# Row flags from the maxima and a one-instruction divisor in the attention stage of a fused attention and mixture-of-experts kernel

## The diff under test

For three steps at a time VectorE now makes, out of the maxima, a divisor of 2^100 for a row without a match (0 for the others) and the added value of 1/768 (0 for the others), in two instructions placed after the third maximum. When the sums are there, one instruction adds 1e-9 to them and takes the larger of that and the flagged divisor, and the reciprocal of it is the weight. The product that made the weight on VectorE and the operation that made the added value on GpSimd are gone; GpSimd's normalisation now waits for the flags and the reciprocal. The mask bits come from an instruction with two tensor inputs, the second being the flip column broadcast along the row, in place of one that takes the column as a scalar per partition.

```diff
--- before.py
+++ after.py
@@ -12,6 +12,7 @@
 P = 128
 BANK = 512
 BIG = 2.0 ** 40
+HUGE = 2.0 ** 100
 
 
 def build(nc, qT, kT, v, proj, domain_probs, w1, w2, w_in, w_out, identity, flip, gate_dram, out):
@@ -59,7 +60,7 @@
             at(i + (4.1, 3.66, 4.24)[i % HQ], "normalise", i)
         for i in range(0, STEPS, HQ):
             at(i + 3.42, "invert", i)
-            at(i + 4.04, "weigh", i)
+            at(i + 2.75, "flag_rows", i)
         for i in range(0, STEPS, 2):
             for n in range(3):
                 u = i // 2 * 3 + n
@@ -199,10 +200,12 @@
         proj_ops = sb("proj_ops", [P, 4, PC], F32R)
         row_negmax = sb("row_negmax", [P, STEPS])
         row_sum = sb("row_sum", [P, STEPS])
-        row_inverse = sb("row_inverse", [P, STEPS])
+        row_divisor = sb("row_divisor", [P, STEPS])
         row_weight = sb("row_weight", [P, STEPS])
         row_even = sb("row_even", [P, STEPS])
         kq_scale = sb("kq_scale", [P, 1])
+        huge = sb("huge", [P, HQ])
+        uniform = sb("uniform", [P, HQ])
         p_raw = sb("p_raw", [P, TT, EXPERTS])
         p_sum = sb("p_sum", [P, TT])
         p_inverse = sb("p_inverse", [P, TT])
@@ -253,7 +256,7 @@
         mask_bits_done = semaphore("mask_bits_done")
         negmax_done = semaphore("negmax_done")
         sums_inverted = semaphore("sums_inverted")
-        weights_done = semaphore("weights_done")
+        rows_flagged = semaphore("rows_flagged")
         turned_low = semaphore("turned_low")
         assembled = semaphore("assembled")
         hidden_low = semaphore("hidden_low")
@@ -282,7 +285,6 @@
         k_scaled = semaphore("k_scaled")
         kq_low_done = semaphore("kq_low_done")
         mask_rows_done = semaphore("mask_rows_done")
-        even_done = semaphore("even_done")
         normed = semaphore("normed")
         x_low_done = semaphore("x_low_done")
         v_low_done = semaphore("v_low_done")
@@ -453,7 +455,7 @@
                 if stage == "project":
                     h, half = key
                     if (h, half) == (0, 0):
-                        e.wait_ge(setup_done, 8)
+                        e.wait_ge(setup_done, 10)
                     if h == 0:
                         e.wait_ge(first_k_bottom, half + 1)
                         e.wait_ge(first_k_low, half + 1)
@@ -579,14 +581,19 @@
             def invert_rows(i):
                 rows = slice(i, i + HQ)
                 e.wait_ge(exp_done, i + HQ)
-                e.tensor_scalar(row_inverse[:, rows], row_sum[:, rows], 1e-9, None, ALU.add).then_inc(sums_inverted, 1)
+
+                e.wait_ge(rows_flagged, 2 * (i // HQ) + 1)
+                e.scalar_tensor_tensor(out=row_divisor[:, rows], in0=row_sum[:, rows], scalar=1e-9, in1=row_divisor[:, rows],
+                                       op0=ALU.add, op1=ALU.max).then_inc(sums_inverted, 1)
                 e.wait_ge(sums_inverted, 2 * (i // HQ) + 1)
-                e.reciprocal(row_inverse[:, rows], row_inverse[:, rows]).then_inc(sums_inverted, 1)
+                e.reciprocal(row_weight[:, rows], row_divisor[:, rows]).then_inc(sums_inverted, 1)
 
             e.memset(proj_ops[:].bitcast(F32), 0.0).then_inc(setup_done, 1)
             e.memset(half_col[:], 0.5).then_inc(setup_done, 1)
             e.memset(kq_scale[TOP, :], SCALE).then_inc(setup_done, 1)
             e.memset(kq_scale[BOTTOM, :], 1.0).then_inc(setup_done, 1)
+            e.memset(huge[:], HUGE).then_inc(setup_done, 1)
+            e.memset(uniform[:], 1.0 / S).then_inc(setup_done, 1)
             for stage, key in ORDER:
                 if stage == "first_operands":
                     half = key[0]
@@ -606,7 +613,7 @@
                             hi, lo = (proj_ops[:, 2 * side + n, at].rearrange("p (c b) -> p c b", c=2) for n in range(2))
                             raw = proj_raw[:].unsqueeze(1).to_broadcast([P, 2, BITS])
                             e.tensor_copy(hi, raw).then_inc(setup_done, 1)
-                            e.wait_ge(setup_done, 5 + 2 * side)
+                            e.wait_ge(setup_done, 7 + 2 * side)
                             e.tensor_tensor(lo, raw, hi.bitcast(F32), ALU.subtract).then_inc(setup_done, 1)
                         e.wait_ge(first_q_high, 1)
                         e.tensor_tensor(q_ops[BOTTOM, 0, cols], raw_q[BOTTOM], q_ops[BOTTOM, 0, cols].bitcast(F32),
@@ -636,8 +643,9 @@
                         e.wait_ge(flips_loaded, 16)
                     if scores_before(h) and half == 0:
                         e.wait_ge(scored, scores_before(h))
-                    e.tensor_scalar(qm_ops[D:D + PC, h % OPS, columns(half)], turn_psum(("project", key))[0:PC, 0:HALF],
-                                    0.0, flips[0:PC, :], ALU.is_gt, ALU.not_equal).then_inc(mask_bits_done, 1)
+                    e.scalar_tensor_tensor(out=qm_ops[D:D + PC, h % OPS, columns(half)], in0=turn_psum(("project", key))[0:PC, 0:HALF],
+                                           scalar=0.0, in1=flips[0:PC, :].to_broadcast([PC, HALF]), op0=ALU.is_gt,
+                                           op1=ALU.not_equal).then_inc(mask_bits_done, 1)
                 elif stage == "mask_rows" and key[0] < 2:
                     h = key[0]
                     e.wait_ge(mask_bits_done, 2 * h + 2)
@@ -651,12 +659,16 @@
                                     negate=True).then_inc(negmax_done, 1)
                 elif stage == "invert":
                     invert_rows(key[0])
-                elif stage == "weigh":
+                elif stage == "flag_rows":
                     i = key[0]
                     rows = slice(i, i + HQ)
-                    e.wait_ge(sums_inverted, 2 * (i // HQ) + 2)
-                    e.scalar_tensor_tensor(out=row_weight[:, rows], in0=row_negmax[:, rows], scalar=BIG / 2, in1=row_inverse[:, rows],
-                                           op0=ALU.is_lt, op1=ALU.mult).then_inc(weights_done, 1)
+                    e.wait_ge(negmax_done, i + HQ)
+                    if i == 0:
+                        e.wait_ge(setup_done, 6)
+                    e.scalar_tensor_tensor(out=row_divisor[:, rows], in0=row_negmax[:, rows], scalar=BIG / 2, in1=huge[:],
+                                           op0=ALU.is_ge, op1=ALU.mult).then_inc(rows_flagged, 1)
+                    e.scalar_tensor_tensor(out=row_even[:, rows], in0=row_negmax[:, rows], scalar=BIG / 2, in1=uniform[:],
+                                           op0=ALU.is_ge, op1=ALU.mult).then_inc(rows_flagged, 1)
                 elif stage == "low_turned":
                     u = key[0]
                     e.wait_ge(turned_high, u + 1)
@@ -874,14 +886,10 @@
                     e.wait_ge(v_high_done, h + 1)
                     e.tensor_tensor(v_ops[:, h % 2, :, D:2 * D], v_raw[:], v_ops[:, h % 2, :, 0:D].bitcast(F32),
                                     ALU.subtract).then_inc(v_low_done, 1)
-                elif stage == "weigh":
-                    i = key[0]
-                    e.wait_ge(weights_done, i // HQ + 1)
-                    e.tensor_scalar(row_even[:, i:i + HQ], row_weight[:, i:i + HQ], 0.0, 1.0 / S, ALU.is_equal,
-                                    ALU.mult).then_inc(even_done, 1)
                 elif stage == "normalise":
                     i = key[0]
-                    e.wait_ge(even_done, i // HQ + 1)
+                    e.wait_ge(rows_flagged, 2 * (i // HQ) + 2)
+                    e.wait_ge(sums_inverted, 2 * (i // HQ) + 2)
                     if i % KT == 1 and KT < i < STEPS - KT:
                         e.wait_ge(mask_rows_done, i // KT)
                     e.tensor_scalar(probs[:, i % PROBS, :], probs[:, i % PROBS, :], row_weight[:, i:i + 1], row_even[:, i:i + 1],
```

## The program it belongs to

```python
q_bits = (np.einsum('bhsd,dk->bhsk', q, proj) > 0).astype(np.int64)
k_bits = (np.einsum('bhsd,dk->bhsk', k, proj) > 0).astype(np.int64)
mask = q_bucket[:, :, :, None] == k_bucket[:, :, None, :]
scores = scale * np.matmul(q, k.transpose(0, 1, 3, 2))
scores = np.where(mask, scores, -1000000000.0)
scores = scores - np.max(scores, axis=-1, keepdims=True)
attn = np.exp(scores)
attn = attn / (np.sum(attn, axis=-1, keepdims=True) + 1e-09)
x = np.matmul(attn, v)                    # then (B*S, H*D)
for e in range(E):                        # experts
    h = np.maximum(x @ w1[e], 0.0)
    out += p[:, e:e + 1] * (h @ w2[e])
h = out @ w_in                            # feed-forward
g = np.where(h >= 1, h, np.where(h <= -1, 0.0, (h + 1) ** 2 / 4))
return g @ w_out
```

## The kernel as it stood

| | before |
|---|---|
| median of 3 runs | 1050.52 us (1050.05 to 1052.01) |
| profiled execution, its own time | 1051.43 us |
| its span in the profile | 1049.3 us |
| TensorE busy | 1022.1 us, 97% |
| VectorE busy | 493.7 us, 47% |
| ScalarE busy | 392.0 us, 37% |
| GpSimd busy | 463.1 us, 44% |
| chain that ended last | TensorE 77%, VectorE 19%, ScalarE 1%, issue 1% |

### Profiler output for the unedited kernel

One profiled execution on the slowest core, in us unless ns is written; L12 is line 12 of the kernel. 1 busy time (PEld: TensorE's weight loads), 2 busy tenths in 40 slices (PEclk: granted clock), 3 DMA queues, 4 the chain that ended last, 5 costly groups with the idle time before them and its releaser, 6 DMA issues.

```text
span 1049.3 us, 12997 instructions
## 1 busy us (share of the span) xinstructions
PE 1022.1 (97%) x4976; PEld 861.7 (82%) x4976; DVE 493.7 (47%) x789; ACT 392.0 (37%) x726; POOL 463.1 (44%) x437
## 2 busy tenths in 40 slices
PE   5899999999999999999999999999999999999998
PEld 3788888888988888888888888888888888888887
DVE  6899999997322222222222222222375334253342
ACT  4788888886311302113021120211225225052240
POOL 2788888875010262442624426243115427053250
PEclk9999999999999999999999999999999999999999
DMA  5744344520510110111101111011110201101002
GB/s 139 209 122 128 100 128 122 129 60 9 201 40 1 41 41 1 41 41 41 41 1 41 40 41 41 1 41 41 41 41 1 81 1 40 41 1 41 1 21 101
DMA packets 28269, 59.94 MB, mean 57 GB/s; under 512 B 3888, under 2 KB 6576, under 8 KB 28080
## 3 DMA queue, kind: packets, MB, share of 16 engines
q1 hardware_dynamic: 27888, 58.72, 18.9%
q10 hardware_dynamic: 320, 0.39, 0.1%
HBM read 38.24 MB, written 3.17 MB: 39 GB/s over the span
## 4 chain that ended last, share of the span: by engine, by line
PE 77%; DVE 19%; issue 1%; ACT 1%; SPq 0%; DMA 0%; ACTq 0%
PE psum L443 75%; DVE row_negmax L650 7%; DVE probsT_lo L663 7%; DVE qm_ops L639 2%; DVE attn_raw L672 1%; DVE row_inverse L582 1%; PE psum L512 1%; DVE row_weight L658 1%; PE psum L499 1%; PE psum L485 1%; ACT probs L787 0%; PE psum L487 0%; DVE row_inverse L584 0%; DMA kq_raw<-in_qT 0%; SPq L380 0%
## 5 line engine op out<-in xcount | busy, mean ns | idle before, releaser
L443 PE MATMUL psum<-x_hi,w_hi 128*128 128x512 f32 (+1 forms) x592 | 227.0, 384 | 0.0
L443 PE MATMUL psum<-x_lo,w_hi 128*128 128x512 f32 (+1 forms) x592 | 226.9, 383 | 0.0
L443 PE MATMUL psum<-x_hi,w_lo 128*128 128x512 f32 (+1 forms) x592 | 226.9, 383 | 0.0
L846 POOL TENSOR_TENSOR w_lo<-w_raw,w_hi 128x512 fp32r<-128x512 f32 x96 | 123.3, 1291 | 221.7 <-ACT w_hi L755 221.7
L826 ACT ACTIVATE h_hi<-psum 128x512 fp32r<-128x512 f32 (+1 forms) x92 | 54.2, 589 | 390.6 <-PE psum L443 390.6
L688 DVE SCALAR_TENSOR_TENSOR h_lo<-psum,h_hi 128x512 fp32r<-128x512 f32 (+1 forms) x92 | 62.6, 680 | 187.5 <-ACT h_hi L826 187.5
L443 PE MATMUL psum<-h_hi,w_hi 128*128 128x512 f32 x384 | 149.4, 389 | 0.0
L443 PE MATMUL psum<-h_lo,w_hi 128*128 128x512 f32 x384 | 149.4, 389 | 0.0
L443 PE MATMUL psum<-h_hi,w_lo 128*128 128x512 f32 x384 | 149.4, 389 | 0.0
L909 POOL TENSOR_TENSOR acc<-acc,tmp 128x512 f32<-128x512 f32 x72 | 93.2, 1295 | 119.1 <-DVE tmp L708 119.1
L443 PEld LDWEIGHTS psum<-x_hi,w_lo 128*128 128x128 f32 x592 | 111.2, 188 | 21.9
(11 more groups left out here) (75 smaller groups left out, 1481.9 us busy)
## 6 DMA issues: line engine op xcount, KB each, us to landing
w_raw<-in_w SPq DMA_DIRECT2D x16, 1024.0 KB, 5.2
w_raw<-in_w_in SPq DMA_DIRECT2D x4, 1024.0 KB, 5.0
w_raw<-in_w_out SPq DMA_DIRECT2D x4, 1024.0 KB, 5.1
v_raw<-in_v SPq DMA_DIRECT2D x16, 192.0 KB, 2.5
gate<-gate_dram SPq DMA_DIRECT2D x1, 3072.0 KB, 9.6
out<-acc SPq DMA_DIRECT2D x12, 256.0 KB, 2.0
kq_raw<-in_kT SPq DMA_DIRECT2D x15, 192.0 KB, 3.1
kq_raw<-in_qT SPq DMA_DIRECT2D x15, 192.0 KB, 3.4
```

Of the source, the lines that this page charges most:

```text
L443: made = e.matmul(psum[:, bank, 0:width], left, right, start=t == 0 and n == 0, stop=t == MT - 1 and n == 2)
L846: e.tensor_tensor(w_lo[:, u % 2, t, :], w_raw[:, u % 2, t, :], w_hi[:, u % 2, t, :].bitcast(F32), ALU.subtract).then_inc(w_low_done, 1)
```

## A guess before measuring

VectorE was taken to bound the attention stage. Per time, -0.25 (mask bits) - 0.20 (product) + 0.35 + 0.07 (flags) = -0.03 us, -1 us in all; 2 to 3 us shorter waits gave 1047 us, range 1037 to 1073.

## On the chip

Change in run time: +0.75%.

| | before | after |
|---|---|---|
| median | 1051.11 us (1050.05 to 1052.01, 4 runs) | 1059.37 us (1057.30 to 1060.12, 4 runs) |
| ratio | | 1.0075, 95% interval 1.0063 to 1.0088 |
| span of the profiled execution | 1049.3 us | 1057.9 us |
| VectorE busy | 493.7 us | 500.8 us |
| GpSimd busy | 463.1 us | 455.4 us |

The kernel became slower by about 8 us. GpSimd was given 8 us less work and the kernel gained nothing by it; VectorE was busy 7 us longer.

The account below looks back on a forecast made before the run.

Parts of the forecast that it names:

- VectorE sets the pace in attention: Attention stage: VectorE, busy 49.19 us of 50, moves the end almost one for one, 32 times.
- The mask bits save about 0.25 us a time: Attention, VectorE: mask bits, shorter and overlapping both neighbours by 0.09 us, save about 0.25 us, 8 us in all.
- The first flag instruction costs 0.35 us: Attention, VectorE: about 0.07 us of work, but allowed 0.35 us because GpSimd is usually busy there.
- the second slips in for 0.07 us: Attention, VectorE: the second flag instruction should get in before GpSimd's next operation, at about 0.07 us.
- The divisor's first step is left at nothing: Attention, VectorE: its 503 ns mean is mostly a wait; the new form also reads SBUF, so no change counted.
- GpSimd's lighter load and earlier weights give 2 to 3 us: Attention: weights ready earlier for GpSimd, and its lighter load, shorten some waits by 2 to 3 us more.
- Slower if the second flag instruction waits for the whole of GpSimd's next operation: Attention, VectorE: about 0.95 us more in most of 32 places, 1075 us; slower in all given 0.37.

## Afterwards

### Why the prediction was wrong

The main cause of the slowdown is shown: two new VectorE instructions, on the engine that sets the pace, wait for a running GpSimd operation to end, the first in 25 of 32 places and the second in 2. They took 495 and 206 ns on average, where their shortest ones took 161 and 147 ns, which is (334 + 59) ns x 32 = 12.6 us of waiting. With both replaced by reciprocals, in the same places and with the same waits and semaphores, they took 176 and 146 ns and the kernel 1047.24 us, against 1059.37 us for the change and 1051 us before. (The reciprocals leave the flags out, so this is a test and not a repair.)

Why these instructions wait and the reciprocals do not is argued and not shown, since no run changed the number of inputs alone. The Trainium skill, "SBUF — State Buffer", section "Who interferes with whom", says that a VectorE instruction with two SBUF inputs contends with a GpSimd instruction that reads SBUF, and one with a single input outside the two-port modes does not. The traces agree as far as they go: the flags have two SBUF inputs, and all 25 long first ones ended with a GpSimd operation; the reciprocals have one, and each of three elements took 143 to 182 ns in every run.

Point by point, as the prediction put it:

- *VectorE sets the pace in attention, and what it gains or loses moves the end one for one.* Right. VectorE's lengths changed by +22.4 us (flags), -9.3 (weight product), -2.5 (divisor) and -1.9 (mask bits), +8.7 us in all, and the span grew by 8.6 us, all of it ahead of the long matmul stage.
- *The mask bits save about 0.25 us a time, 8 us in all.* This is the step that failed most. With the new form put in alone the kernel took 1049.06 us beside 1050.67, ratio 0.9986, which is 1.5 us. The instruction became 59 ns shorter (0.55 us; the forecast's estimate was 0.52), but the 0.03 us gaps on both sides, which the prediction expected to turn into overlaps of 0.09 us, stayed. (By its own lengths and gaps, 0.09 us shorter and 0.12 us on each side, its term would even have been 0.33 us.) The gaps stayed too when input and output were put on the same partitions (1049.49 us beside 1050.79). They could have been read beforehand: in the kernel before, the sum of the two attention parts shows the same gap in 15 of the 16 places of odd heads (in the other it waits 1.3 us), where it writes to partitions 64 to 127, and overlaps its predecessor by 0.08 us in all 16 places of even heads, where it writes to 0 to 63, with the same instruction in both.
- *The first flag instruction costs 0.35 us, the second slips in for 0.07 us.* The mechanism was right, the size too small. The first took 0.50 us. The second did slip in, in 30 of 32 places, but waited a whole operation in the other two: 0.21 us on average. Less some 0.08 us of overlap each, that is 0.55 us a time in place of 0.42, about 4 us more than forecast. A gap was left out besides: in 18 of the 32 places the first flag stands 0.03 us clear of the maximum that it waits for, where other instructions overlap a maximum by 0.09 us, some 2 us in all (estimate: 18 times 0.12 us).
- *The divisor's first step is left at nothing.* Nearly right: 503 ns became 424 ns, 2.5 us in all. It still waits for GpSimd, as the old form did, but more rarely (18 of 32 times over 0.25 us in place of 24); why more rarely is not shown.
- *GpSimd's lighter load and earlier weights give 2 to 3 us.* They gave nothing that shows: the change in VectorE's lengths leaves no gain over. GpSimd did 8 us less and waited longer for VectorE (25.3 us for the mask bits after, 10.0 us before).
- *Slower if the second flag instruction waits for the whole of GpSimd's next operation, 1075 us.* The right mechanism, mostly in the wrong instruction: it was the first one that paid, for the rest of the running operation. The 1075 us of this rival lay above the stated range of 1037 to 1073 us; that the measured 1059 us lies inside it, on the side that had been given 0.37, is no credit to the sum, which came out at -1 us.

Of the 12 us between forecast and measurement, the mask bits make about 6.5, the flags 4 and their gap 2, GpSimd's missing gain 2.5; the shorter divisor takes 2.5 off.

On the gaps, the Trainium skill, "VectorE: DVE Perf Modes", section "Two Vector instructions with no wait between them", has a rule by which an instruction starts only when all earlier ones have finished, if its output starts in another quadrant of 32 partitions than the last output into the same memory, or its input in another than the last one read there. The rows here agree: mask bits and odd heads (output from partition 64) stand clear by about 0.03 us, even heads overlap by 0.08 to 0.09 us. By that rule neither the new form nor the projection on other partitions could have closed the gap, and neither did; no run changed the output's partition alone.

### What to carry to other kernels

Before adding a small instruction to the engine that sets the pace, look in the trace at whether its kind waits for GpSimd, and what GpSimd does at that moment: three elements per partition cost 0.15 us alone and 0.5 us beside a GpSimd that was busy 38.12 us of 50, while a reciprocal of as many cost 0.18 us inside a GpSimd operation too. Where a group of the same operation spreads from 0.15 to 1 us, lay its ends beside the other engine's; its mean is then a price of the place and not of the work. Before a gap is put down to an instruction's form, look for the same gap behind another instruction.

### What the runs showed of the hardware

- Behind a first flag instruction that had waited for GpSimd, the second, started about 0.08 us before the first one's end, got in ahead of GpSimd's next operation in 23 of 25 places, although that operation can be shown as starting before the first flag ends (it starts at 73.37 us, the flag ends at 73.42). With the old form of the mask bits the second waited in 4 of 32 places in place of 2.
- The same 44 x 384 mask bits took 610 ns with the flip column as a scalar per partition and 551 ns with it as a broadcast tensor input.
- A single-input instruction of another kind did wait: the old divisor's tensor-scalar addition took 158 to 945 ns for three elements, and the 24 of 32 over 0.25 us all ended with a GpSimd operation, while the reciprocal of as many took 175 to 180 ns. So the number of inputs alone does not tell which instruction waits.
